# Attention's denominators and reciprocals one step earlier, one head's denominator per instruction

**Profiler page.** How to read it: one execution, slowest core, us unless ns; L and a number is a source line. 1 busy time by engine, 2 the same in 40 slices (tenths; PEclk the granted TensorE clock), 3 DMA queues, 4 the chain that set the end, 5 groups by cost and what they waited for, 6 DMA issues and landing times.

```text
span 944.4 us, 17996 instructions
## 1 busy us (share of the span) xinstructions
PE 917.8 (97%) x5592; PEld 791.2 (84%) x5593; DVE 589.5 (62%) x1247; ACT 497.5 (53%) x890; POOL 453.7 (48%) x365
## 2 busy tenths in 40 slices
PE   5999999999999999999999999999899999999998
PEld 4888888888877888888888888888799999999997
DVE  7889898899887222222222222222899778778776
ACT  4887778778752222222222222222677777777775
POOL 5633353335445646636544445514677553553221
PEclk9999999999999999999999999999999999999999
DMA  7884354443338798877958587825611110110000
GB/s 181 214 243 133 96 148 131 119 119 79 124 146 279 244 293 266 264 219 228 314 176 269 177 266 258 250 87 176 215 45 45 57 45 1 63 37 1 34 1 34
DMA packets 85206, 143.52 MB, mean 152 GB/s; under 512 B 12578, under 2 KB 44578, under 8 KB 84642
## 3 DMA queue, kind: packets, MB, share of 16 engines
q1 hardware_dynamic: 44240, 72.45, 25.4%
q0 software_dynamic: 19328, 54.53, 17.9%
q10 hardware_dynamic: 21586, 15.87, 6.1%
HBM read 122.90 MB, written 19.92 MB: 151 GB/s over the span
## 4 chain that ended last, share of the span: by engine, by line
PE 69%; DVE 15%; issue 5%; DMA 3%; POOL 3%; ACT 3%; DVEq 0%; ACTq 0%; POOLq 0%
PE ps_o L1275 17%; PE ps_s L1249 16%; PE ps_s L1345 13%; PE ps_t L1330 6%; DVE mx L1476 6%; PE ps_m L1330 3%; PE ps_s L1330 3%; PE ps_s L1260 3%; PE ps_t L1101 2%; DVE qm L1466 2%; DVE tile_t L1453 1%; PE ps_o L1114 1%; ACT prob L848 1%; PE ps_s L1092 1%; DVE km L1469 1%
## 5 line engine op out<-in xcount | busy, mean ns | idle before, releaser
L618 POOL TENSOR_TENSOR w_r<-raw,w_r 128x1024 f32 (+1 forms) x72 | 171.7, 2399 | 106.7 <-DMA raw<-in_moe_w 44.5
L1249 PE MATMUL ps_s<-w_r,xT 128*128 (+1 forms) x744 | 177.1, 394 | 0.1
L1275 PE MATMUL ps_o<-w_r,hT 128*128 x720 | 168.8, 390 | 0.7 <-POOL w_r L618 0.7
L1249 PEld LDWEIGHTS ps_s<-w_r,xT 128*128 128x128 f32 x744 | 137.4, 188 | 28.2 <-issue 0.8
L1275 PEld LDWEIGHTS ps_o<-w_r,hT 128*128 128x128 f32 x720 | 135.0, 188 | 29.1 <-issue 1.2
L1345 PE MATMUL ps_s<-w_r,g_r 128*128 128x512 f32 x549 | 137.4, 395 | 3.8 <-DVE g_r L1809 3.8
L1722 DVE COPY y_sb<-ps_o 128x512 f32<-128x512 f32 x30 | 20.7, 691 | 189.2 <-PE ps_o L1275 189.2
L1345 PEld LDWEIGHTS ps_s<-w_r,g_r 128*128 128x128 f32 x549 | 101.5, 188 | 23.0 <-issue 4.4
L779 POOL TENSOR_TENSOR m<-q,g_r 128x384 f32<-128x384 f32 x64 | 66.3, 1036 | 113.0 <-DVE g_r L1797 112.7
L931 ACT ACTIVATE hT<-ps_s 128x1024 fp32r<-128x1024 f32 x30 | 30.8, 1027 | 154.8 <-PE ps_s L1260 150.0
L848 ACT ACTIVATE prob<-ps_s,nb,sc 128x768 f32<-128x768 f32 x96 | 95.2, 992 | 18.4 <-DVE nb L1481 17.9
(11 more groups left out here) (278 smaller groups left out, 1538.9 us busy)
## 6 DMA issues: line engine op xcount, KB each, us to landing
w_r<-in_moe_w POOLq DMA_DIRECT2D x32, 1024.0 KB, 8.5
raw<-in_moe_w SPq DMA_DIRECT2D x56, 512.0 KB, 3.6
q_in<-in_q SPq DMA_DIRECT2D x56, 176.0 KB, 3.4
k_in<-in_k SPq DMA_DIRECT2D x56, 176.0 KB, 3.6
y_slots<-y_sb ACTq DMA_DIRECT2D x31, 256.0 KB, 3.9
xg<-x_slots ACTq DMA_DIRECT2D x118, 64.0 KB, 3.6
raw<-in_moe_w SPq DMA_DIRECT2D x16, 256.0 KB, 3.2
raw<-in_moe_w_in SPq DMA_DIRECT2D x8, 512.0 KB, 5.8
```

Of the source, the lines that this page charges most:

```text
L618: pool.tensor_tensor(of_chunk(buf, 1, n), raw[:, par, :], of_chunk(buf, 0, n).bitcast(F), ALU.subtract).then_inc(split_done, 1)
L1249: mm = pe.matmul(ps_s[0][:, o * 512:o * 512 + 512], xT[:, par, part, c * P:c * P + P], w_r[:, buf, wpart, col:col + 512], start=(c == 0 an ...
L1275: mm = pe.matmul(y_bank(i), hT_of(i)[:, half, c * P:c * P + P], w_r[:, buf, whalf, col:col + DM], start=(c == 0 and half == 0 and whalf == 0),
```

**Starting point.**

- median of three runs: 950.63 us (949.12 to 950.9)
- span of the profiled execution: 944.4 us
- TensorE busy: 917.8 us, 97%
- VectorE (DVE) busy: 589.5 us, 62%
- ScalarE (ACT) busy: 497.5 us, 53%
- GpSimd (POOL) busy: 453.7 us, 48%

**Computes.**

```python
mask = q_bucket[:, :, :, None] == k_bucket[:, :, None, :]
scores = scale * np.matmul(q, k.transpose(0, 1, 3, 2))
scores = np.where(mask, scores, -1e9)
scores = scores - np.max(scores, axis=-1, keepdims=True)
attn = np.exp(scores)
attn = attn / (np.sum(attn, axis=-1, keepdims=True) + 1e-09)
return np.matmul(attn, v)
...
x = _moe_ref(x=x, **moe_kwargs)          # top-2 routing over 8 experts
return _moe2_ref(x=x, **moe2_kwargs)     # rational activation between two products
```

**Modification.** The two instructions that `normalise` had at its head become functions of their own. `denominators` makes one instruction per head, each behind its own wait, and stands behind A's row maximum of step t for the sums of step t-2; `shares` takes both reciprocals, behind B's row maximum. `normalise` of these sums comes at the head of step t+1. At the end of the last pair, where no further steps follow, both stand ahead of the last two `normalise`.

```diff
-            def normalise(n, t, last):
+            def denominators(n, t):
+
                 e = n * T + t + 1
                 for hh in range(2):
                     dve.wait_ge(exp_done[hh], e)
-                dve.tensor_scalar(den[:, :, t], rs[:, :, t], 1e-9, None, ALU.add).then_inc(den_done, 1)
-                dve.wait_ge(den_done, e)
+                    dve.tensor_scalar(den[:, hh, t:t + 1], rs[:, hh, t:t + 1], 1e-9, None, ALU.add).then_inc(den_done, 1)
+
+            def shares(n, t):
+
+                dve.wait_ge(den_done, 2 * (n * T + t + 1))
                 dve.reciprocal(rinv[:, t, :], den[:, :, t]).then_inc(rinv_done, 1)
+
+            def normalise(n, t, last):
+                e = n * T + t + 1
                 dve.wait_ge(rinv_done, e)
                 dve.wait_ge(o_turned, e)
                 o = o_bank(last, t)
...
                     for what in DVE_STEP:
+                        m, _, u = back(n, par, t - 2)
                         if what == "A max":
                             softmax(n, t, 0)
+                            if not (first and t < 2):
+                                denominators(m, u)
                         elif what == "B max":
                             softmax(n, t, 1)
+                            if not (first and t < 2):
+                                shares(m, u)
...
                     first_places(5, 6, 7)
+                    denominators(n, T - 2)
+                    denominators(n, T - 1)
+                    shares(n, T - 2)
+                    shares(n, T - 1)
                     normalise(n, T - 2, last)
                     place(2)
                     normalise(n, T - 1, last)
```

**Effect.** The edit saved 0.72% of the run time.

| | kernel before | with the change |
|---|---|---|
| median, device us | 948.86 (6 runs) | 941.68 (6 runs) |
| range | 946.42 to 950.9 | 938.08 to 942.08 |
| ratio, 95% interval | | 0.9928 (0.9908 to 0.9948) |
| span of the profiled execution | 944.4 | 939.8 |

The change makes the kernel 0.72% faster, 0.52 to 0.92%.

What follows compares the result with a forecast made beforehand. The prediction took VectorE to bind attention. It summed 1.4 us won on issue and 3.6 us of held time, less 0.8 us for TensorE-bound steps, to 4.2 us off: 946.4 us, range 942.5 to 950.0.

Steps and rivals of the forecast that it cites:

- Both terms of the sum: Attention's predicted gain: 3.6 us of held denominator time, and 1.4 us on issue less 0.8 us given back.
- two thirds of the held time: Attention's denominators: of 5.4 us held, two thirds counted in steps that VectorE binds, 3.6 us off.
- the small instructions at the head of a step: Head of each attention step: two instructions nothing overlaps; moving them wins 1.4 us, less 0.8 us given back.
- only 0.03 us a step is won on issue: Attention's 46 steps: 0.37 us leaves the head, some 0.34 us returns behind other work, 1.4 us won in all.
- steps bound by TensorE: Attention steps where B's maximum comes later and scaling waited for the turned output anyway: 0.8 us taken back.
- 0.37 us from denominator to scaling: Head of an attention step: time from the denominator's start to the first scaling pass, with nothing overlapping, 0.37 us.
- 0.34 us of new cost: Behind unrelated work in attention: two denominators and a reciprocal delay following instructions by 0.30 to 0.39 us a step.
- The stages behind: Stages after attention: bound by TensorE, they should move forward whole.
- The rival, 954.2 us,: Attention: B's maximum and exponential put off 0.2 us every step; 24 steps lose 0.15 us, nothing won; slower's chance 0.06.

**Why the prediction had the direction right and the size too small.**

The kernel took 941.68 us against a forecast of 946.4, below the range's 942.5. It gained 7.2 us where 4.2 were forecast. The forecast started from 950.63 us, the median of the first three runs of the kernel before; over six runs that is 948.86, and this alone took 1.8 us of the 4.7 us by which the forecast lay too high. The direction and both mechanisms were right: GpSimd lengthened denominators of two columns, and small instructions at the head of a step overlapped with nothing. Both terms of the sum were too small.

**The main cause: GpSimd held VectorE's denominators.** Before the change one instruction added 1e-9 to both heads' sums, a form of two columns, and twelve times in attention it ran into a GpSimd instruction and ended only with it. Take pairs of heads 1 to 6, counted from 0, where TensorE's clock was full in every trace: they took 195.31 us before and 187.48 us with the change, 7.83 us less. In them the excess over an undisturbed 0.13 us is 4.99 us (twelve durations that sum to 6.55 us, less 12 x 0.13). With the addition replaced in place by a sum over an axis of length one, which is not held, these pairs became 4.70 us shorter (190.61 us), and the kernel 4.7 us faster (944.45 against 949.11 us). The prediction counted two thirds of the held time as lying on the path, 3.6 us; the run showed nearly all of it, 4.70 of 4.99 us. Every one of the twelve steps became shorter by its own held time, to within 0.05 us, so all twelve lay in steps that VectorE bound. Eleven stood at the heads of steps 2 and 5 of a pair. Six ran into GpSimd's copy into `qm` (1.46 us, at the head of step 2), and six into a split of the experts' weights (`w_r`, 2.4 us), which the prediction did not look at, as here at the head of a step 5 (VectorE, then GpSimd, before):

```profile
203.37 0.45 DVE L1488 TENSOR_SCALAR den<-rs 128x2 f32<-128x2 f32 x1
```

```profile
201.42 2.37 POOL L642 TENSOR_TENSOR w_r<-raw,w_r 128x1024 fp32r<-128x1024 f32 x1
```

That one column is not held was read rightly from the scale, 0.15 us amid a GpSimd instruction.

The Trainium skill's page "SBUF — State Buffer", section "Who interferes with whom", says that a VectorE instruction in a two-port mode and a GpSimd instruction exclude each other for a whole instruction, and that on this chip a reduction never takes part. By the Trainium skill's page "VectorE: DVE Perf Modes", section "Mode 2×_2P — use both read ports for one tensor", a one-source operation in SBUF can enter such a mode if its outermost dimension longer than one is even, or odd and equal in source and target. Two columns meet this; one column has no such dimension, and the section does not say what follows then. The traces agree for the two-column addition and the sum, and show the third case beside them: the two-column addition took up to 1.76 us where it was moved as it was, the one-column addition stays at 0.144 us on average and the two-column sum at 0.133 us.

**The second cause: the small instructions at the head of a step, forecast at 0.6 us net, measured 3.1 us.** This is the step of the prediction that failed most: "only 0.03 us a step is won on issue, 1.4 us over 46 steps", less 0.8 us for steps bound by TensorE. Beyond the hold, the change made pairs 1 to 6 shorter by 190.61 - 187.48 = 3.13 us, by pair 0.24, 1.16, 0.22, 0.89, 0.10 and 0.52 us. Two runs divide it: with the split denominators moved and the reciprocal left at the head these pairs took 189.33 us, 1.28 less than with the sum in place, and moving the reciprocal too took off the other 1.85. The prediction set 0.37 us from denominator to scaling, read from pair 5, where the cost is lowest, against 0.34 us of new cost. In steps 2 and 3 of pair 5 the change won 0.04 and 0.06 us a step beyond the hold, near the forecast 0.03, but by luck, since both sides were too large by about 0.1 us. Taking the two instructions from the head brought the scaling only 0.26 us nearer to the transpose ahead of it (1.27 to 1.01 us). Behind other work the pair of denominators moves the next instruction back by 0.13 us (0.37 from a bias to the next comparison, where it was 0.24) and the reciprocal by 0.08 us, 0.21 together. In other pairs the difference did not stay so small, since the scaling did not start 0.20 us after the reciprocal: in most steps of pairs 1 and 3 it took 0.31 us, in steps 3 to 5 of pairs 2 and 4 0.40 to 0.55 us. VectorE's timeline before, in pair 2:

```profile
95.21 0.13 DVE L1488 TENSOR_SCALAR den<-rs 128x2 f32<-128x2 f32 x1
95.37 0.17 DVE L1490 RECIPROCAL rinv<-den 128x2 f32<-128x2 f32 x1
95.92 0.19 DVE L1496 TENSOR_TENSOR lg_head<-ps_o,rinv 128x32 f32 x1 [0.39 <-DVE rinv L1490]
```

From 95.21 to 95.92 it is 0.71 us. Pairs 1 and 3 are the first body of the kernel's loop and pairs 2 and 4 the second; in both the scaling's target is indexed by the loop's register. The waits list showed the longer gaps before the change as 1.9 us in seven times, and the prediction passed over it. Pairs 2 and 4 alone gave 2.05 of the 3.13 us. With the reciprocal's result ready long before, the gap is gone: the change leaves none of that wait. With the reciprocal alone back at the head, the wait returned as 2.3 us and the kernel was 3.6 us slower than the change on the same chip (944.43 against 940.83 us), 1.85 us of it in pairs 1 to 6. Why the gap is long stays open: that it is address arithmetic done only after the wait is argued, not shown, and it would not tell why the second body of the loop has more of it than the first.

**Steps bound by TensorE** cost more than the 0.8 us forecast, and the other steps won more than the 1.4 us. Beyond the hold, steps 0 to 4 of pairs 1 to 6 became 5.84 us shorter together, and the last steps of these pairs 2.71 us longer (in pairs 1 to 5 from some 4.9 to some 5.4 us): there VectorE has caught up with TensorE and waits for the turned output, 4.3 us between 60 and 240 us where it was 1.2. From 150 to 260 us the chain of waits now runs mostly over TensorE's products and turns.

**The stages behind moved forward whole**, as forecast: 357.5 and 357.6 us from the first expert product to the last.

**The rival, 954.2 us,** that the moved instructions put off B's exponential with nothing won, did not come about. A nearer danger was missed: with the same move but both denominators still in one addition the kernel took 962.7 us. The new place lies where GpSimd splits the tile just turned, and the hold came back three times a pair. A form that is not held is what makes the move pay, be it one column a head or the sum (941.76 us with both denominators in one sum at the new place). Split but not moved, the denominators gave 2.55 us (945.67 against 948.22), split and moved with the reciprocal 7.4 us.

**What to carry to other kernels.**

A tiny VectorE instruction can cost as much as the GpSimd instruction it runs into; look at the spread of durations of small one-source operations in SBUF (here 0.12 to 0.70 us in one group), and where it ends with GpSimd's, change the form (one column, or a reduction) before moving it. Ask which GpSimd instructions they run into: here half were not in the attention tiles' own work. Take the cost of a chain of small dependent instructions from every body of a loop and not from its best stretch, and read the waits of the instruction behind it: in one loop body a gap of 0.20 us was up to 0.55 us. When such instructions move, set their new place against the other engine's timeline first, since an instruction placed behind the same producer can meet it in every round, as here three times a pair.

**What the runs showed of the hardware.**

- A two-column addition took up to 1.76 us and ended 0.02 to 0.03 us after the GpSimd instruction that it had run into; a two-column sum over an axis of length one, in the same position amid a GpSimd instruction of 1.82 us, took 0.15 us. The form decides, not the size.
- A second one-column addition behind the first cost 0.05 us at the head of a step, half of what I had expected.
- TensorE's clock can be at its lower level for some microseconds between 20 and 32 us of an execution (granted clock of this stretch 0.57, 0.72, 0.86 or 1.00) and at the higher one in the next execution of the same kernel; a weight load of 128 columns took 0.33 us there and 0.19 elsewhere. The kernel's whole time followed roughly: 945.3 us at a mean clock of 1.000, 951.1 and 951.3 us at 0.991. Why one execution has it and another has not, these runs do not tell.
